# The last rows of the first layer placed in line, ahead of the second layer's loop

### Which function is being tuned?

```python
B, H, S, D = 4, 8, 768, 48                     # first an attention with a decaying state
for t in range(S):
    state = f[:, :, t, :, None] * state + einsum('bhd,bhe->bhde', k[:, :, t], v[:, :, t])
    y[:, :, t] = einsum('bhd,bhde->bhe', q[:, :, t], state)
x = y as (N=3072, 384)
# first layer of experts, E=8, F=1024: argmax of the cosine with the embedding picks the expert
out[mask] = gate_w[mask, None] * (relu(x[mask] @ w1[e]) @ w2[e])
# second layer: rows with x @ w_skip <= 0 pass through, the others go to one of 8 experts
do_compute = x @ w_skip > 0
e_idx = argmax(x @ w_gate); gate_w = softmax weight of the chosen expert
out[do_compute] = x + gate_w * (relu(x @ w1[e]) @ w2[e])
```

### What was edited?

Four things. On TensorE the turns, the transposes, the ranks and the 0/1 products of the late rows stand in line ahead of the second layer's loop; the extra pass of the loop only waits for the plan. Before the ranks 10, and behind them 20, matmuls of zeros are added to a bank that is being filled. On VectorE the last unit's slots and 0/1 matrices come ahead of its gates, and GpSimd waits for the slots before it makes the low parts. On the DMA queue expert 1's first weights and padding are issued with expert 0's padding, not in the second layer's first unit, and the second load of unit 0's rows waits for both paddings. On ScalarE the copy of `xs` to `resid` follows the seventh step of every second-layer unit, not the fourth.

```diff
@@ -262,6 +262,7 @@
         row_stored = [sem(f"row_stored{k}") for k in range(SLOTS)]
         pad_made, area_cleared, rows_again = sem("pad_made"), sem("area_cleared"), sem("rows_again")
         late_split, late_done, late_placed = sem("late_split"), sem("late_done"), sem("late_placed")
+        slots_known = sem("slots_known")
         rows_sent, slot_free = sem("rows_sent"), [sem(f"slot_free{k}") for k in range(SLOTS)]
         plan_ready, counts_ready = [sem(f"plan_ready{m}") for m in range(2)], [sem(f"counts_ready{m}") for m in range(2)]
         pads_in = [sem(f"pads_in{m}") for m in range(2)]
@@ -484,6 +485,10 @@
                                  pad_row[:].rearrange("p (c x) -> p c x", c=1).to_broadcast((P, blocks, ROW))).then_inc(pads_in[m], 16)
 
                 pad(0)
+                if m == 1:
+                    wait_split(sp, E + 1, 1)
+                    load_w1(1, 1)
+                    pad(1)
 
                 def rows_at(first_row, size, m=m):
                     return sorted_rows[m][bass.ds(first_row, size * P), :].rearrange("(c p) x -> p c x", p=P)
@@ -563,7 +568,7 @@
                 rows_there = 16 * units_before
                 sp.sem_inc(f["residual"], 1)
                 sp.wait_ge(f["xt"], KD)
-                sp.wait_ge(pads_in[1], 16)
+                sp.wait_ge(pads_in[1], 32)
                 for k in range(MIXED_SLOTS):
                     sp.wait_ge(row_sent[k], rows_there)
                 settle(sp)
@@ -597,11 +602,12 @@
                         sp.wait_ge(f["xt"], KD)
                         settle(sp)
                         with sp.If(e < E - 1):
-                            e_next = within(e + 1, 1, E - 1)
-                            wait_split(sp, we + 1, 1)
-                            settle(sp)
-                            load_w1(1, e_next)
-                            pad(e_next)
+                            with sp.If(e > 0):
+                                e_next = within(e + 1, 1, E - 1)
+                                wait_split(sp, we + 1, 1)
+                                settle(sp)
+                                load_w1(1, e_next)
+                                pad(e_next)
 
                     in_first(sp, 1, size, j, small, weights_of_next)
 
@@ -787,6 +793,7 @@
                     send_sorted(k)
                     send_direct(k)
                 confirm_routed(u + 1)
+            pool.wait_ge(slots_known, 1)
             for k in range(MIXED_SLOTS):
                 n = P if k < SLOTS else HB
                 pool.wait_ge(late_split, k + 1)
@@ -1147,16 +1154,47 @@
 
                     over_experts(pe, 0, unit_mixed, first_rows)
                     last = total_units(pe, 0)
-                    turn_rows(last, EARLY_PARTS, 2)
-                    turn_rows(last, LATE_PARTS, KD)
-                    pe.wait_ge(s["x_lo"], KD * last + KD)
-                    pe.wait_ge(fs[1]["xs_first"], 16)
+
+                    def add_nothing(count):
+                        with pe.Fori(0, count):
+                            for i in range(10):
+                                pe.matmul(ps_take[0][:, 0:P], zeros[:], zeros[:], start=False, stop=False, skip_group_check=True)
+
+                    def finish_first_layer(g=g, s=s, last=last, turn_rows=turn_rows):
+                        turn_rows(last, EARLY_PARTS, 2)
+                        turn_rows(last, LATE_PARTS, KD)
+                        pe.wait_ge(s["x_lo"], KD * last + KD)
+                        pe.wait_ge(fs[1]["xs_first"], 16)
+                        settle(pe)
+                        for kd in range(KD):
+                            for slot in range(SLOTS):
+                                pe.matmul(ps_take[kd][:, slot * P:(slot + 1) * P], xs[:, slot, kd * P:(kd + 1) * P], ident[:],
+                                          is_transpose=True, start=(slot == 0), stop=False, skip_group_check=True)
+                        add_nothing(1)
+                        rank(g, last + 1, MIXED_SLOTS, ps_rank_u, ps_count_u)
+                        settle(pe)
+                        add_nothing(2)
+
+                    def add_late(slot, kd, part):
+
+                        return pe.matmul(ps_take[kd][:, 0:SLOTS * P], part[:, slot, kd * P:(kd + 1) * P], placed[:, slot, :],
+                                         start=False, stop=(slot == MIXED_SLOTS - 1 and part is late_lo), skip_group_check=True)
+
+                    finish_first_layer()
+                    for slot in range(MIXED_SLOTS):
+                        pe.wait_ge(late_placed, slot + 1)
+                        pe.wait_ge(late_split, slot + 1)
+                        if slot < MIXED_SLOTS - 1:
+                            for kd in range(KD):
+                                add_late(slot, kd, late_hi)
+                        pe.wait_ge(late_done, slot + 2)
+                        for kd in range(KD):
+                            if slot == MIXED_SLOTS - 1:
+                                add_late(slot, kd, late_hi)
+                            ins = add_late(slot, kd, late_lo)
+                            if slot == MIXED_SLOTS - 1:
+                                ins.then_inc(fs[1]["xt"], 1)
                     settle(pe)
-                    for kd in range(KD):
-                        for slot in range(SLOTS):
-                            pe.matmul(ps_take[kd][:, slot * P:(slot + 1) * P], xs[:, slot, kd * P:(kd + 1) * P], ident[:],
-                                      is_transpose=True, start=(slot == 0), stop=False, skip_group_check=True)
-                    rank(g, last + 1, MIXED_SLOTS, ps_rank_u, ps_count_u)
                     continue
 
                 def take_rows(next_u, s=s):
@@ -1195,26 +1233,8 @@
                         if slot == 0:
                             take_rows(u + 1)
 
-                def add_late(slot, kd, part, s=s):
-
-                    return pe.matmul(ps_take[kd][:, 0:SLOTS * P], part[:, slot, kd * P:(kd + 1) * P], placed[:, slot, :],
-                                     start=False, stop=(slot == MIXED_SLOTS - 1 and part is late_lo), skip_group_check=True)
-
-                def first_rows(s=s):
-
-                    for slot in range(MIXED_SLOTS):
-                        pe.wait_ge(late_placed, slot + 1)
-                        pe.wait_ge(late_split, slot + 1)
-                        if slot < MIXED_SLOTS - 1:
-                            for kd in range(KD):
-                                add_late(slot, kd, late_hi)
-                        pe.wait_ge(late_done, slot + 2)
-                        for kd in range(KD):
-                            if slot == MIXED_SLOTS - 1:
-                                add_late(slot, kd, late_hi)
-                            ins = add_late(slot, kd, late_lo)
-                            if slot == MIXED_SLOTS - 1:
-                                ins.then_inc(s["xt"], 1)
+                def first_rows():
+
                     pe.wait_ge(plan_ready[1], 1)
                     settle(pe)
 
@@ -1452,7 +1472,7 @@
                         act.activation(h_hi[:, kf, 0:size], ps_h[kf % 3][:, 0:size], ACT.Relu).then_inc(s["h_hi"], 1)
                         if kf * at_once < SLICES // 2:
                             in_first(act, 1, size, j, small, lambda: second_weights(kf))
-                        if kf == 3:
+                        if kf == 6:
                             act.wait_ge(s["row"], SLOTS * u + 3)
                             act.wait_ge(rows_again, 16)
                             act.activation(resid[:], xs[:], ACT.Copy).then_inc(s["residual"], 1)
@@ -1860,18 +1880,39 @@
                 more = fresh[0:HB, SLOTS, :] if size == LARGE else pad_row[0:HB, GATE:GATE + 2]
                 ch.link(dve.tensor_copy(kept[0:HB, SLOTS, :], more))
 
-            def place_rows(ch, u, rows_first=True):
-
-
-                g = gs[1]
+            def make_gates(ch, u):
+
                 nt = MIXED_SLOTS
                 total = cols[:, 2, 0:nt]
-                dve.wait_ge(g["exp"], u + 1)
+                dve.wait_ge(gs[1]["exp"], u + 1)
                 ch.link(dve.tensor_reduce(total, expd[:, 0:nt, :], AX.X, ALU.add))
                 ch.link(dve.tensor_scalar(total, total, 1e-9, None, ALU.add))
                 ch.link(dve.reciprocal(row_send[:, :, GATE], total))
-                if rows_first:
-                    dve.wait_ge(fs[0]["row"], MIXED_SLOTS * u + 7)
+
+            def place_late(ch, u):
+
+                g = gs[1]
+                nt = MIXED_SLOTS
+                dve.wait_ge(g["onehot"], u + 1)
+                dve.wait_ge(g["rank"], u + 1)
+                ch.link(dve.tensor_tensor(slot_e[:, 0:nt, :], ps_rank_u, next_slot[:].to_broadcast((P, nt, E)), ALU.add))
+                ch.link(dve.tensor_tensor(slot_e[:, 0:nt, :], slot_e[:, 0:nt, :], onehot_b[:, 0:nt, :], ALU.mult))
+                ch.link(dve.tensor_reduce(cols[:, 3, 0:nt], slot_e[:, 0:nt, :], AX.X, ALU.add))
+                for slot in range(nt):
```

(18 more changed lines are left out.)

### What did one profiled run look like?

One profiled execution on the slowest core, in us unless ns is written; L12 is line 12 of the kernel. 1 busy time (PEld: TensorE's weight loads), 2 busy tenths in 40 slices (PEclk: granted clock), 3 DMA queues, 4 the chain that ended last, 5 costly groups with the idle time before them and its releaser, 6 DMA issues.

```text
span 661.7 us, 15544 instructions
## 1 busy us (share of the span) xinstructions
PE 622.9 (94%) x4919; PEld 584.4 (88%) x4920; DVE 429.1 (65%) x929; ACT 313.6 (47%) x526; POOL 179.7 (27%) x218
## 2 busy tenths in 40 slices
PE   7999999999459999999999999995989999999997
PEld 6888888888359999999999999994989999999997
DVE  6887998989538484756565665745655556447752
ACT  3576677776223444343434343432643535436640
POOL 8322225434540013313131415054211010111111
PEclk9999999999769999999999999997999999999999
DMA  9999968651237072736252645512577455465610
GB/s 154 148 201 205 212 125 170 144 116 57 91 132 257 7 272 66 253 95 218 76 211 75 230 142 167 205 57 96 164 269 233 137 192 168 142 236 179 207 37 25
DMA packets 145114, 102.08 MB, mean 154 GB/s; under 512 B 106319, under 2 KB 135994, under 8 KB 145072
## 3 DMA queue, kind: packets, MB, share of 16 engines
q1 hardware_dynamic: 137904, 88.81, 50.1%
q0 software_dynamic: 7168, 12.73, 5.3%
HBM read 80.26 MB, written 30.68 MB: 168 GB/s over the span
## 4 chain that ended last, share of the span: by engine, by line
PE 79%; DVE 10%; issue 5%; DMA 3%; ACT 1%; POOL 1%; SPq 1%; DVEq 0%; POOLq 0%
PE bank_a L1084 7%; PE bank_a L1085 7%; PE bank_a L1086 7%; PE banks_y L1095 4%; PE banks_y L1094 4%; PE banks_y L1093 4%; PE bank_b L870 2%; PE bank_b L1084 2%; PE banks_y L948 2%; PE bank_b L1085 2%; PE bank_b L1086 2%; PE banks_y L940 2%; PE banks_s L927 2%; PE banks_s L1106 2%; PE bank_b L1093 2%
## 5 line engine op out<-in xcount | busy, mean ns | idle before, releaser
L1555 DVE TENSOR_TENSOR w_lo<-raw_w,w_hi 128x768 fp32r<-128x768 f32 x128 | 115.0, 951 | 32.7 <-ACT w_hi L1243 32.7
L1243 ACT ACTIVATE w_hi<-raw_w 128x768 fp32r<-128x768 f32 x128 | 99.1, 836 | 9.9 <-issue 9.9
L1084 PE MATMUL bank_a<-x_hi,w_hi 128*128 128x384 f32 (+2 forms) x288 | 97.7, 339 | 1.7 <-DVE x_lo L1892 0.7
L1085 PE MATMUL bank_a<-x_lo,w_hi 128*128 128x384 f32 (+2 forms) x288 | 95.4, 331 | 0.0
L1086 PE MATMUL bank_a<-x_hi,w_lo 128*128 128x384 f32 (+2 forms) x288 | 95.3, 331 | 0.0
L748 POOL DMA_INDIRECT sorted_rows<-row_send,slot_idx x32 | 34.0, 1062 | 186.0 <-DVE slot_idx L1881 178.5
L758 POOL DMA_INDIRECT out<-row_send,out_idx x24 | 24.4, 1016 | 167.3 <-DVE row_send L1950 154.0
L1084 PEld LDWEIGHTS bank_a<-x_hi,w_hi 128*128 128x128 f32 x288 | 54.1, 188 | 6.8 <-issue 4.1
L1452 ACT ACTIVATE h_hi<-bank_a 128x384 fp32r<-128x384 f32 (+1 forms) x48 | 21.6, 450 | 72.5 <-PE bank_a L1086 72.5
L1085 PEld LDWEIGHTS bank_a<-x_lo,w_hi 128*128 128x128 f32 x288 | 54.2, 188 | 0.6
L1086 PEld LDWEIGHTS bank_a<-x_hi,w_lo 128*128 128x128 f32 x288 | 54.1, 188 | 0.7
(11 more groups left out here) (299 smaller groups left out, 1530.5 us busy)
## 6 DMA issues: line engine op xcount, KB each, us to landing
raw_w<-in_moe_w SPq DMA_DIRECT2D x30, 1536.0 KB, 7.4
sorted_rows<-pad_row SPq DMA_DIRECT2D x9, 582.0 KB, 3.9
raw_f<-in_f_logit SPq DMA_DIRECT2D x32, 144.0 KB
raw_k<-in_k SPq DMA_DIRECT2D x32, 144.0 KB, 3.9
raw_q<-in_q SPq DMA_DIRECT2D x32, 144.0 KB, 4.3
raw_v<-in_v SPq DMA_DIRECT2D x32, 144.0 KB, 3.7
xs<-sorted_rows SPq DMA_DIRECT2D x10, 388.0 KB, 3.8
xs<-sorted_rows SPq DMA_DIRECT2D x6, 582.0 KB, 4.5
```

Source lines behind the costliest of these rows:

```text
L1084: pe.matmul(bank, hi, x_hi[:, kd, 0:size], start=(kd == 0), stop=False)
L1085: pe.matmul(bank, hi, x_lo[:, kd, 0:size], start=False, stop=False)
L1243: act.activation(w_hi[:, sl, :], raw_w[:, sl, :], ACT.Copy).then_inc(w_split_hi, 1)
L1555: dve.tensor_tensor(w_lo[:, sl, :], raw_w[:, sl, :], w_hi[:, sl, :].bitcast(F32), ALU.subtract).then_inc(w_split_lo, 1)
```

### What were the times without the change?

| | |
|---|---|
| median of 3 runs | 664.52 us |
| the profiled execution's own time | 663.45 us |
| its span in the trace | 661.7 us |
| TensorE busy, matmuls / weight loads | 622.9 us (94%) / 584.4 us (88%) |
| VectorE, ScalarE, GpSimd busy | 429.1, 313.6, 179.7 us |
| chain that ended last | PE 79%, DVE 10%, issue 5%, DMA 3% |

### Did it help?

Change in run time: +1.2%.

| | before | after |
|---|---|---|
| median | 664.88 us (4 runs, 664.15 to 665.5) | 672.99 us (4 runs, 671.3 to 674.75) |
| profiled execution's own time | 663.45 us | 673.01 us |
| its span | 661.7 us | 671.2 us |

The change makes the kernel slower: ratio 1.0123, with a 95% interval of 1.0094 to 1.0151.

A forecast was written before the change was run, and what follows sets the result against it. TensorE was taken to bound the kernel. Earlier start -1.8 us, clock +2.0 us and the vanished wait for rows -1.7 us summed to -1.5 us, giving 663.0 us, between 657.5 and 666.5 us.

The forecast's parts named there:

- The products start at 455.6 us and end near 460.0 us: Between the layers: slots ahead of gates bring the first 0/1 matrix at 455.6 us; products end near 460.0, not 466.6 us.
- Behind the products the loop's entry costs 6.3 us, and the layer starts at 465.6 us: Second layer's entry: 6.3 us from the last wait at about 459.2 us; start near 465.6 us, 1.8 us earlier.
- The early load: Unit 0 of the second layer: expert 1's padding no longer queues behind its weights, so a 1.7 us wait goes.
- About 2 us go to the clock: Second layer's first unit: after 5 us without work it runs at half speed for some 4.5 us, losing about 2 us.
- The wait of 1.7 us for the next rows goes, and the later copy to resid costs nothing: Second layer: the 1.7 us wait in unit 0 goes; the later copy leaves next rows just in time, counted as nothing.
- The sentence on the way to slower: Entry of 6.3 us after the last product, clock's 2.3 us, some tenths per unit for rows: 666.5 us; slower 0.23.

### Why was the prediction wrong?

The forecast was 663.0 us (657.5 to 666.5), a gain; measured was 672.99 us against 664.88 us, 1.2% slower. Point by point:

- **The products start at 455.6 us and end near 460.0 us: right within 0.6 us.** They ran from 455.0 to 460.5 us, with the low parts of GpSimd ready at 459.1 us (458.9 us forecast), and with the zeros ahead of them the granted clock was 1.00 until they ended. One reading behind it was off: the kernel before had its first 0/1 matrix at 458.1 us, not at 457.4 us, as the first of the four took 1.22 us of their 2.34 us.
- **Behind the products the loop's entry costs 6.3 us, and the layer starts at 465.6 us: the step that failed.** TensorE's wait for issue was 12.65 us and the start 473.2 us, 7.6 us later than forecast. The mechanism was right and its size wrong, and so was the point from which it was counted: the forecast took the low parts at 459.2 us for the last wait, but the pass waits for the plan, which VectorE ended at 461.2 us, 2.0 us later. From there to the first unit it was 12.0 us, not 6.3 us. The 6.3 us had been read off the kernel before as the idle time ahead of the products, which there stood inside the extra pass. But that is only the first part of the way in: behind the products the loop has to go back and into the first unit's body, and in the kernel before that part lay under 6.6 us of products, most of them at half clock, and left no gap but 0.5 us for `x_lo`. In line, nothing covers either part. The longer passage in the trace before, 12.45 us of issue ahead of the first layer, stood beside the 6.3 us and wasn't used; whether it has the same parts no run shows. With the products alone put back into the pass the kernel took 667.0 us, 6.0 us less (5.3 us by the ratios to the kernel before). With the pass taken out on TensorE, the products left in line and the weight load late, the wait for issue ahead of the layer went from 9.8 us to nothing and the layer started at 462.7 us, not 470.6 us; but the time was 669.99 us against 671.03 us, within the noise, as TensorE then waited 5.6 us for the next unit's rows. **The main cause of the loss is this: the products had hidden TensorE's way through the loop, and moving them ahead of it let them end 6.4 us earlier and laid open 12.65 us behind them.**
- **The early load was counted as pure gain: wrong.** Issued at 461.2 us, it fills the DMA engines (share 1.00 from 463 to 468 us) just as the loop's code is fetched. With only this load put back to its old place the second packet of instructions came at 465.7 us, not 468.2 us, the start was 2.5 us earlier and the time 671.03 us (ratio 1.0093, 1.0076 to 1.0109; with the load early 1.0123, 1.0094 to 1.0151). With the load alone in the old kernel, where the code is fetched before it, the ratio was 1.0002 (0.9984 to 1.0021): the wait for the next rows went, and a wait of 2.3 us for `h_lo` came, behind the second load of unit 0's rows, which waits for both paddings. The delay of the start showed only together with the first point.
- **About 2 us go to the clock: right in kind.** The clock was at 0.52 from 473 to 478 us; the stretch from the layer's start to the next unit's `x_hi` took 1.3 us more, with the rows' wait in it somewhat changed.
- **The wait of 1.7 us for the next rows goes, and the later copy to resid costs nothing: wrong as a sum.** The rows of the next unit came up to 1.3 us late in three units. With the copy back behind the fourth step alone every such wait vanished and the kernel took 670.15 us, 2.8 us less. The copy gates the load of the next rows; three steps later, its landing passes the moment at which TensorE wants them. The slack should have been worked out per unit from the copy's end, the issue and the landing.

The sum that the runs give is a layer that starts 5.7 us later, 1.3 us more in its first unit, and 2.5 us for the later copy: 9.5 us, the difference of the two spans. The sentence on the way to slower named the right mechanism and two of the right terms, but with 6.3 us for the entry it stopped at 666.5 us, 6.5 us short of the measured time.

The Trainium skill, "Runtime: NRT & Kernel Launch", section "Instruction fetch mechanics", says that code is fetched in blocks of 16 KiB by a DMA queue of the sequencer's own, ahead only in a straight line, and that a taken branch out of the window held forces a fetch before the work goes on. The runs agree in what they show: three packets of 0.02 MB stand near the entry of the loop with the pass and one without it, and the last of the three started 1.6 us before TensorE's first product and took 1.1 us. But without the pass two others stand in the second unit, at 486.8 and 492.3 us. That the packets hold TensorE back is argued from these times and from their delay under the load; the profile doesn't name their engine. What isn't settled is how the 9.8 us of issue that are left with the weight load late split between fetches, the load of the plan's entry into registers and the branches themselves, nor why the two first packets stand 0.5 us apart in the kernel before and 3.3 us apart with the products put back in the changed kernel.

### What carries over to other kernels?

Idle time that is put down to issue ahead of an operation in a loop can be a cost of the path there and not of the operation, as it was here: moving the operation ahead of the loop left the path, and took away what covered the rest of it. Before such a move, ask what runs under each piece of control flow now and what will afterwards, and on which wait the path ends. Taking out a pass that has become empty brings the start forward (8.0 us here), but the time only if the rows of the next unit come earlier too. And don't issue a large load just when an engine is about to jump, nor move a copy that gates a load by three steps without the slack in hand.

### What did the runs show of the hardware?

- A weight load of 1.5 MB that streamed at the same time put off a packet of instructions: the second one came 6.8 us after the first with the load, 4.0 us without, and TensorE started 2.5 us later. With a load of 0.5 MB, in one run, it came 4.4 us after the first, and TensorE started at the same 470.7 us.
- The clock fell while TensorE was at work again. In the run without the pass, TensorE stood from 460.1 to 462.7 us, came back at the full clock, and fell to the lower one from 464 to 467 us with its products back to back; here an idle stretch was paid for after its end (windows, PE first, the granted clock ahead of the DMA share):

```profile
462.00:464.00 2.00, 1.32 (x11) 1.33 (x12) 0.72 (x2) 0.00 (x0) 1.39 (x3) 1.00 0.73 269
464.00:467.00 3.00, 3.00 (x17) 3.00 (x16) 1.84 (x3) 2.23 (x4) 2.39 (x3) 0.50 0.28 92
```

- VectorE's 0/1 matrices took 0.41 us in the quickest of the four before, 0.47 us in the median, and 1.22 us in the one that ran beside a subtraction of GpSimd. After the change three of the four ran beside GpSimd's subtractions, from 454.8 us, and the median was 1.17 us (2.34 us for the four before, 3.68 us after). The Trainium skill, "SBUF — State Buffer", section "SBUF: two separate sides", says that VectorE in its two-port modes and GpSimd hold a shared port pair one at a time, for a whole instruction; the trace agrees with that, at 1.17 us where GpSimd's operations take 1.12 us in the median, though no row shows the mode that VectorE is in. The slots ahead of gates thus brought the first matrix forward by 3.1 us (458.1 to 455.0 us), and the last by only 1.0 us (459.2 to 458.2 us).
